# Pair 1's means ahead of its local scores, and a pair's values loaded behind the local values of the pair before

**Profiler page.** One profiled execution on the slowest core, in us unless ns is written; L12 is line 12 of the kernel. 1 busy time (PEld: TensorE's weight loads), 2 busy tenths in 40 slices (PEclk: granted clock), 3 DMA queues, 4 the chain that ended last, 5 costly groups with the idle time before them and its releaser, 6 DMA issues.

```text
span 697.1 us, 16104 instructions
## 1 busy us (share of the span) xinstructions
PE 674.5 (97%) x6029; PEld 611.0 (88%) x6030; DVE 397.1 (57%) x946; ACT 266.5 (38%) x596; POOL 165.9 (24%) x181
## 2 busy tenths in 40 slices
PE   6889999999999999999999999998989999999996
PEld 4678888899899899899899998887979999989894
DVE  6766776842157467377277398634718557265370
ACT  4445655542212113122122124335616655355341
POOL 3568867430000100100100302033030320312011
PEclk9999999999999999999999999999999999999999
DMA  7778876630310110200200531335546466375301
GB/s 267 204 206 240 240 227 189 168 102 0 123 46 1 30 16 0 45 0 0 45 0 0 164 147 20 149 83 180 176 152 224 156 226 235 113 250 182 132 31 39
DMA packets 45461, 83.82 MB, mean 120 GB/s; under 512 B 10858, under 2 KB 19052, under 8 KB 45296
## 3 DMA queue, kind: packets, MB, share of 16 engines
q1 hardware_dynamic: 40928, 72.26, 34.6%
q0 software_dynamic: 4496, 11.07, 5.0%
HBM read 73.83 MB, written 11.18 MB: 122 GB/s over the span
## 4 chain that ended last, share of the span: by engine, by line
PE 94%; DVE 2%; issue 1%; ACT 1%; DMA 1%; POOL 0%; SPq 0%; POOLq 0%; DVEq 0%
PE ps L822 29%; PE ps L941 16%; PE ps L933 16%; PE ps L864 14%; PE ps L704 6%; PE ps L767 3%; PE ps L729 2%; PE ps L750 2%; PE ps L779 2%; PE ps L719 2%; PE ps L746 1%; PE ps L923 1%; DVE w_s L1335 1%; PE ps L992 1%; DMA w_r<-in_w3t 1%
## 5 line engine op out<-in xcount | busy, mean ns | idle before, releaser
L822 PE MATMUL ps<-x_s,w_s 128*128 128x384 f32 x1152 | 201.8, 335 | 0.0
L822 PEld LDWEIGHTS ps<-x_s,w_s 128*128 128x128 f32 x1152 | 199.8, 188 | 0.6 <-issue 0.2
L941 PE MATMUL ps<-w_s,h_s 128*128 128x512 f32 x504 | 116.8, 391 | 0.9 <-DVE h_s L1335 0.9
L933 PE MATMUL ps<-x_s,w_s 128*128 128x256 f32 (+2 forms) x768 | 111.5, 306 | 3.7 <-issue 3.2
L933 PEld LDWEIGHTS ps<-x_s,w_s 128*128 128x128 f32 x768 | 109.8, 192 | 5.2 <-issue 4.0
L941 PEld LDWEIGHTS ps<-w_s,h_s 128*128 128x128 f32 x504 | 93.9, 188 | 20.3 <-DVE h_s L1335 1.1
L864 PE MATMUL ps<-w3o_s,h_s 128*128 128x512 f32 x432 | 101.0, 392 | 0.0
L864 PEld LDWEIGHTS ps<-w3o_s,h_s 128*128 128x128 f32 x432 | 80.4, 188 | 16.3
L1492 DVE CUSTOM_DVE_ANT_0 junk<-x_sb,wg 128x512 f32<-128x512 f32 x128 | 88.4, 690 | 4.1 <-DVE logits L1492 1.3
L1485 DVE TENSOR_TENSOR p_sb<-a_sb,ps 128x384 f32<-128x384 f32 x48 | 26.6, 555 | 110.5 <-ACT a_sb L1187 105.4
L1335 DVE TENSOR_TENSOR w_s<-e_raw,w_s 128x512 fp32r<-128x512 f32 (+1 forms) x96 | 81.1, 867 | 6.9 <-ACT w_s L1205 4.6
(11 more groups left out here) (149 smaller groups left out, 675.2 us busy)
## 6 DMA issues: line engine op xcount, KB each, us to landing
e_raw<-in_ew SPq DMA_DIRECT2D x16, 2048.0 KB, 8.5
qk_b<-in_qk SPq DMA_DIRECT2D x16, 582.0 KB, 5.8
v_b<-in_v SPq DMA_DIRECT2D x16, 288.0 KB
x_rows<-x_sb SPq DMA_DIRECT2D x18, 256.0 KB, 4.9
w_r<-in_w3t SPq DMA_DIRECT2D x16, 256.0 KB, 3.3
vw_b<-in_vwin SPq DMA_DIRECT2D x16, 240.0 KB, 3.9
vw_b<-in_vwin SPq DMA_DIRECT2D x16, 192.0 KB, 4.4
w_r<-in_wo SPq DMA_DIRECT2D x8, 256.0 KB, 6.9
```

What stands on the lines that cost most here:

```text
L822: mm = nc.tensor.matmul(ps[:, 2 * (f % 2) + w, 0:C], w_s[:, s, col:col + P], x_s[:, r, k, :], start=(k == 0 and n == 0), stop=(k == KD - 1 ...
L933: mm = nc.tensor.matmul(ps[:, f % 2, 0:width], w_s[:, s, k * FF + f * P:k * FF + (f + 1) * P], x_s[:, r, k, c0:c0 + width], start=(k == 0 ...
L941: mm = nc.tensor.matmul(ps[:, 4 + m, :], h_s[:, s, f, P * m:P * (m + 1)], w_s[:, r, col:col + D], start=(f == 0 and n == 0), stop=(f == KF ...
```

**Timings so far.**

| | before |
|---|---|
| median of 3 runs | 695.38 us |
| the profiled execution: time, span | 698.88 us, 697.1 us |
| PE busy | 674.5 us (97%) |
| DVE, ACT, POOL busy | 397.1, 266.5, 165.9 us |
| chain that ended last | PE 94%, DVE 2%, issue 1%, ACT 1%, DMA 1% |

**Computes.**

```
q, k, v: 4 batches x 8 heads x 576 x 64        # attention, two parts added
out_d  = softmax(scale * mean4(q) @ mean4(k).T) @ mean4(v)      # over means of 4 positions
scores = where(|i - j| < 4, scale * q @ k.T, -1e9)              # local part, a band
x      = repeat(out_d, 4) + softmax(scores) @ v                 # -> 2304 x 512
x      = ((x @ w1) * (x @ w2)) @ w3 @ w_out                     # 512 -> 1024 -> 1024 -> 512
e      = argmax(x @ w_gate); gate = softmax(x @ w_gate)[e]      # 8 experts
out    = gate * (relu(x @ ew1[e]) @ ew2[e])
```

**Change tried.** On VectorE and ScalarE the prologue handles pair 1's mean scores before its local scores, so ScalarE's exponentials of the means come between the copies of pair 0's transposes; the two normalizations of pair 1 change places (`turn` gives their order for the semaphore's count). On SyncE the load of q/k for pair i+3 now stands ahead of the loads of pair i's values, and these wait for the local values of pair i-1 in place of pair i-2, but for the last two pairs.

```diff
-            def next_v(i, b):
-                sp.wait_ge(s_pvl, i - 1)
+            def next_v(i, b, done):
+                sp.wait_ge(s_pvl, done)
                 settled(sp)
                 load_vw(i, b)
                 sp.wait_ge(s_vm, i)
...
+            next_qk(4, 0)
             with sp.Fori(1, KD) as j:
                 for b in range(2):
                     i = 2 * j + b
-                    next_qk(i + 2, b)
                     next_half(i, b, j + 1)
-                    next_v(i, b)
+                    next_qk(i + 3, 1 - b)
+                    next_v(i, b, i)
                     sp.wait_ge(s_whi, i - 1)
                     settled(sp)
                     load_w1(j, b)
             for i in range(2 * KD, PAIRS):
-                if i + 2 < PAIRS:
-                    next_qk(i + 2, i % 2)
                 if i + 2 < NHALF:
                     next_half(i, i % 2, i // 2 + 1)
-                next_v(i, i % 2)
+                if i + 3 < PAIRS:
+                    next_qk(i + 3, (i + 3) % 2)
+                next_v(i, i % 2, i if i + 2 < PAIRS else i - 1)
...
             w3_hi(0, 1)
-            copy_transposes(0, (0, 1, 2))
+            copy_transposes(0, (0,))
+            exp_means(1, 1)
+            copy_transposes(0, (1, 2))
             exp_local(1, 1)
-            exp_means(1, 1)
...
-            def norm(i, done, probs, first, n, k, step):
+            def norm(i, done, probs, first, n, k, step, turn):
...
-                dve.wait_ge(s_norm, i * 4 + 1 + 2 * step)
+                dve.wait_ge(s_norm, i * 4 + 1 + 2 * turn)
...
-            softmax(1, 1)
-            norm_means(1, 1)
+            max_means(1)
+            max_local(1, 1)
             dve.wait_ge(s_foldfree, 1)
             nc.vector.sem_inc(s_olfree, 1)
+            norm_means(1, 1, 0)
+            norm_local(1, 1, 1)
```

More of the change, by code:

```diff
@@ L1394, in norm, with norm_means, norm_local @@
                 ts(inv_all[:, cols], sums, 1e-9, None, ALU.add).then_inc(s_norm, 1)
-                dve.wait_ge(s_norm, i * 4 + 1 + 2 * step)
+                dve.wait_ge(s_norm, i * 4 + 1 + 2 * turn)
                 nc.vector.reciprocal(inv_all[:, cols], inv_all[:, cols]).then_inc(s_norm, 1)
-                dve.wait_ge(s_norm, i * 4 + 2 + 2 * step)
+                dve.wait_ge(s_norm, i * 4 + 2 + 2 * turn)
                 tt(probs, probs, inv_all[:, cols].unsqueeze(2).to_broadcast([P, n, k]), ALU.mult
                    ).then_inc(done, 1)
[L1401 to L1405, removed]
+            def norm_means(i, b, turn=1):
+                norm(i, s_dnorm, pd[b][:], NW, ND, SD, 1, turn)
+            def norm_local(i, b, turn=0):
+                norm(i, s_lnorm, pl[b][:, :, 0:KW], 0, NW, KW, 0, turn)
             def softmax(i, b):
```

**Outcome.** New time over old: 1.017, so slower.

The changed kernel takes 709.62 us (median of 4 runs, 708.83 to 710.70) against 695.26 us for the kernel before: a ratio of 1.017, with a 95% interval of 1.0132 to 1.0208. It is slower by about 14 us. The other 3 us of the difference between the medians stay unexplained: the traced execution of the kernel before, at 698.88 us, was slower than its timed ones.

A forecast was written before the change was run, and what follows sets the result against it. TensorE was taken to set the pace, busy throughout each running pair, so gain had to come from the entry. 1.2 + 0.5 + 0.3 - 0.4 = 1.6 us less than 695.4 gave 693.8 us, between 691.7 and 696.0.

The forecast's parts named there:

- what late values cost: First pairs: values land late, their slack falling from more than a pair to some 6 us; 0.4 us against the change.
- the strongest way to the other side: Every pair: late values make PE wait 0.4 us in 14 pairs, 699.8 us; slower by over 0.3% had chance 0.09.
- the new order of the loads can win nothing in the pairs and only lose: Running loop: PE is busy 7.60 of 7.60 us a pair, so reordered loads can only lose, if one comes late.
- Third term: First fold, at granted clock 0.68: less idling may leave the clock higher; 0.3 us counted of up to 1.7 us.
- First term: Entry, before pair 2's mean scores: pair 1's means start about 1.4 us earlier, covering PE's 1.26 us wait; 1.2 us gained.
- Second term: Pair 1's mean scores: 2.07 us idle, taken for instruction fetch behind the values' loads, shrinks with later values; 0.5 us gained.
- the 2.0 us forecast for the entry: Entry: gains of 1.2 us from earlier means, 0.5 us from less idling and 0.3 us from the clock.

**Why the prediction was wrong.**

**The main cause.** The loss of 1.7% comes from one load. The four-position v of a pair, which GpSimd sums before TensorE can multiply it with the mean probabilities, is issued so late in the changed kernel that the sum isn't ready. TensorE waited for it in 8 pairs, 7.1 us in all, against none before, and behind four of these waits it ran on at a lower clock; the time from pair 2 to the first dense product grew by 13.4 us. Moving that one load ahead of the new wait, with all else of the change kept, brought the time from 1.7% above the kernel before back to 0.1% above it (ratio 1.0011, 0.9982 to 1.0040). Shortening GpSimd's work behind the load by about 1 us, with the loads as late as in the changed kernel, brought it to 0.4% above it.

**The step that failed: what late values cost.** The prediction named this mechanism and gave it 0.4 us in the sum, for the first pairs only; the traces show 13.4 us. As the strongest way to the other side it had 0.4 us in each of 14 pairs, 699.8 us in all; the waits alone came near that (7.1 us against 5.6), and the slower matmuls behind them, which it left out, cost about as much again. It noted correctly that the slack, the time from the load's issue to its use, falls to some 6 us (elsewhere it has the values issued some 5 us later, where the traces show about 3, as the slack was 8.8 to 9.6 us before), but never set the need against it. In one pair of the changed kernel v is issued at 65.35 us and TensorE comes to its product at 71.41 (72.19 less the 0.78 us that it waited): 6.1 us of slack. The need is 4.3 us to land, 1.3 and 0.7 us for the two additions and some 0.5 us between them: 6.8 us. All of these but the landing time could be read in the trace of before, and the landing time bounded by its neighbours there (3.9 to 5.8 us for the windows and q/k). Before rounding that is 0.78 us more than the slack, just what TensorE waited. Over the eight pairs that waited the slack was 5.5 to 7.0 us. Not every pair waits, which fits what releases the loads: the next pair's v is released by the local values that TensorE finishes just ahead of its wait, so a wait and a slow fold behind it lengthen the slack of the next. Behind three of the slow folds it was 8.9 to 9.1 us and no wait followed. Behind waits without a slow fold it went either way: the first wait, of 0.83 us, was followed by one of 1.30 us.

**Two edits feed it.** The order alone (q/k's 582 KB, and q/k's own wait for its buffer, now ahead of v in the one queue, with the old wait and the new prologue) measured 0.85% slower, the later wait alone in the old order 1.25%, both 1.7%. A later wait for the v of the means alone, with the windows sent ahead as before, cost nothing measurable (1.0017, 0.9982 to 1.0053). So it is the time at which v lands against the time of its use that counts, and not the wait as such. That the new order of the loads can win nothing in the pairs and only lose, as the prediction said, was borne out; that it would lose next to nothing was not.

**Third term, the clock (0.3 us in favour): wrong in sign over the whole.** The first fold, which the prediction had in view, ran as slow as before (4.58 us against 4.59). Pair 1's fold and the matmuls ahead of it did run faster (3.00 us against 3.71 for the fold), which won 1.6 us in this trace. That may be luck: over the eight traces of all variants the two folds of the entry took 7.6 to 9.1 us together (8.3 before, 7.6 in the changed kernel), and 9.1 with the new prologue and the old loads. But later four of the folds behind such waits ran at a lower granted clock (0.73 over 6.3 to 6.4 us behind three of the waits, after 1.00 up to the end of the first of these) and took 4.1 to 4.5 us in place of 3.0, 5.0 us in all. In each variant where the waits were gone or lasted at most 0.81 us each no fold past the entry ran slow, so this is a part of the same loss. Of the 13.4 us by which the way from pair 2 to the first dense product grew, 6.9 are idle time of TensorE and 6.5 are longer busy time for the same matmuls, 5.0 of them in the slow folds and the rest in the smaller matmuls. Which wait lowers the clock isn't settled: waits of 0.82, 0.94, 1.30 and 1.33 us were followed by a slow fold, waits of 0.78, 0.83 and 0.87 us were not; with the later wait alone those of 0.88 and 0.90 us were and one of 0.94 us wasn't; with the order alone those of 0.86 and 1.06 us were. The Trainium skill, "TensorE: Matmul & The Clock Gate", section "A second HAM failure mode: psum-queue depth-cycling", tells of a kernel in which TensorE "micro-idles between MM groups frequently enough" for the clock to go down and up. This case's trace agrees, with idle times of about a microsecond and folds of 4.1 to 4.5 us.

**First term, pair 1's means earlier (1.2 us): the wait went, the time did not.** The 1.26 us wait is gone in the trace, but TensorE now stands 1.98 us, where it stood 0.64 us, in the middle of the first local values, waiting for nothing that the profile shows. With the prologue alone the kernel measured 0.9998 (0.9971 to 1.0025) and showed the same exchange (1.86 us). In all five traces with the new prologue this idle time is 1.86 to 2.68 us, in the three with the old one 0 to 0.64. TensorE resumes at 26.86 us before, 26.35 changed and 26.10 with the prologue alone, though it had arrived there 1.9 and 2.0 us earlier in the last two. The prediction had seen this kind of idle time one pair later and took it for the fetch of instructions, but didn't ask whether the 0.64 us here would absorb what was won in front of it. That it is the fetch is still only argued: it stands in the first pass through the loop's code alone. The Trainium skill, "Runtime: NRT & Kernel Launch", section "Instruction fetch mechanics", says that each sequencer fetches its instructions in 16 KiB blocks through a DMA queue of its own. The page of the profile agrees in part: it has two instruction queues (0.38 MB in 23 packets and 0.11 MB in 14), with 16.5 KB a packet in the first and 7.9 KB in the second.

**Second term, the entry's other idle time (0.5 us): right in direction.** It fell from 2.07 to 1.19 us, 0.9 us less. The prediction ascribed this to the later issue of the values. But with the later wait alone it was 1.42 us, with the prologue alone 1.56 and with only the load of the means' v later 3.88, while in the four traces with q/k's load ahead of the values', one of them with the old wait, it was 0 to 1.26 us. So it goes with the order of the loads, as far as one trace of each can show, and why isn't known.

**The entry as a whole.** The changed kernel began pair 2's slot 3.0 us sooner than the kernel before, 0.5 us of it won ahead of the change's first effect, 0.9 us from the shorter idle time in pair 1 and 1.6 us from the faster matmuls behind it. That is more than the 2.0 us forecast for the entry, and it was lost more than four times over in the pairs that followed.

**What to carry to other kernels.**

When a load is moved later behind a new wait, take the slack from its issue to the moment its last consumer needs it, and put the whole need beside it: time to land with what now stands ahead of it in the same queue, plus the work of the helper engine in between. A shortfall of about a microsecond can come back turn after turn in a loop that has no slack of its own (here in 8 pairs), and on TensorE it may bring slower matmuls behind it; here that nearly doubled the cost. If loads have to wait for a buffer, send first those whose consumer is a helper engine with work to do before the critical engine can go on, and let the ones that TensorE reads directly follow; here that left two waits, 1.4 us in all.

**What the runs showed of the hardware.**

Idle times of TensorE of 0.8 to 1.3 us, 9 to 18 us apart in otherwise full work, were followed in four of seven cases by slow folds, and by a granted clock of 0.73 over the next 6.3 to 6.4 us where it was read; with those idle times gone the slow folds were gone too. A gain in front of an idle time that the profile ascribes to nothing can vanish in it entirely: 1.26 us won, 1.2 to 1.3 us more idling 3 us later, in two traces. And such idle time is unsteady: in pair 1 it ran from none at all to 3.88 us across the traces, a range wider than the whole gain of 1.6 us that was forecast.
